# Scaled angle weights, x rounded on ScalarE, and half of the token weights split later

## The diff under test

The scale 1/(2 pi) of the angles moves from ScalarE's pass over each tile's angles into the angle weights `w_att`: ScalarE now casts a piece with the scale and also scales the raw piece in place, for the low part. The rounding of turned x (`xth`) moves from VectorE to ScalarE, where the first two stand ahead of the last evacuation of the attention stage. ScalarE's copy of turned x to `resid` moves behind the sine and cosine of its step. Of the eight pieces of `w_tokr`, four are split in the angle loop as before, and four behind it, on VectorE and GpSimd; TensorE starts the first half of mixing when four pieces are there, and the second when all eight are.

```diff
--- before.py
+++ after.py
@@ -64,6 +64,7 @@
 SCALE = 1.0 / np.sqrt(D)
 ROUND = float(3 << 22)
 TWO_PI = 2 * 3.1415925
+INV_TURN = float(1.0 / (2 * np.pi))
 
 
 HALF_R = TPB * CH
@@ -194,7 +195,6 @@
         theta_done = sem("theta_done")
         turns_done = sem("turns_done")
         rest_done = sem("rest_done")
-        scaled_done = sem("scaled_done")
         abs_done = sem("abs_done")
         sin_done = sem("sin_done")
         cos_done = sem("cos_done")
@@ -493,7 +493,7 @@
             over_pairs(pool, pair_step)
 
             def angle_step(n, s):
-                if not is_later(n, JOBS_WR):
+                if not is_later(n, JOBS_WR // 2):
                     lo("wr", n, J_WR + n, s)
                 if is_tile(n - 2):
                     pool.wait_ge(sin_done, n - 1)
@@ -507,6 +507,8 @@
 
             over_steps(pool, angle_step)
 
+            for n in range(JOBS_WR // 2, JOBS_WR):
+                lo("wr", n, J_WR + n, n % 2)
             for n in range(JOBS_WI):
                 lo("wi", n, J_WI + n, n % 2)
             for b in range(B):
@@ -568,6 +570,13 @@
                 act.activation(pt[h][0][0:COLS, :], turned(0), ACT.Copy).then_inc(pt_done, 1)
                 act.activation(pt[h][1][0:COLS, :], turned(1), ACT.Copy).then_inc(pt_done, 1)
 
+            def round_x(t, s):
+
+                act.wait_ge(xt_done, t + 1)
+                if t >= 2:
+                    act.wait_ge(theta_done, t - 1)
+                act.activation(by_k(xth[s][:, :]), turned_x(s), ACT.Copy).then_inc(xth_done, 1)
+
             def x_turned(t, s):
 
                 act.wait_ge(xtl_done, t + 1)
@@ -578,8 +587,10 @@
 
                 act.wait_ge(w_loaded[s], m * 16 + 16)
                 for high, _, first, cols, at_raw in pieces(stage, n):
-                    last = act.activation(high[:, ds(first, cols)], raw[s][:, at_raw:at_raw + cols], ACT.Copy)
-                last.then_inc(angle_w_hi, 1)
+                    act.activation(high[:, ds(first, cols)], raw[s][:, at_raw:at_raw + cols], ACT.Copy,
+                                   scale=INV_TURN)
+                    act.activation(raw[s][:, at_raw:at_raw + cols], raw[s][:, at_raw:at_raw + cols], ACT.Copy,
+                                   scale=INV_TURN).then_inc(angle_w_hi, 1)
 
             act.preload_act_table(ACT.Exp)
             exps((0, 0, 0), 0, 0)
@@ -592,6 +603,9 @@
                 exps(pair, 1, 1)
                 if more:
                     exps(after(pair), 0, 0)
+                else:
+                    round_x(0, 0)
+                    round_x(1, 1)
                 evacuate_turned(pair, 1)
                 if more:
                     exps(after(pair), 0, 1)
@@ -602,12 +616,8 @@
             x_turned(1, 1)
 
             def angle_step(n, s):
-                if is_tile(n - 1):
-                    act.wait_ge(theta_done, n)
-                    act.activation(angle_bank(1 - s), angle_bank(1 - s), ACT.Copy, scale=1.0 / (2 * np.pi)
-                                   ).then_inc(scaled_done, 1)
                 if is_tile(n + 1) and is_later(n, 1):
-                    x_turned(n + 1, 1 - s)
+                    round_x(n + 1, 1 - s)
                 if is_tile(n - 2):
                     act.wait_ge(rest_done, n - 1)
                     act.activation(rows(zi, n - 2, DM), ang[s][:, :], ACT.Sin, scale=-TWO_PI
@@ -619,6 +629,8 @@
 
                     act.activation(cosine(s), cosine(s), ACT.Sin, bias=consts[:, 0:1], scale=-TWO_PI
                                    ).then_inc(cos_done, 1)
+                if is_tile(n + 1) and is_later(n, 1):
+                    x_turned(n + 1, 1 - s)
                 if is_tile(n - 3):
                     act.wait_ge(zr_done, n - 2)
                     act.activation(rows(zh, n - 3, DM), zr[1 - s][:, :], ACT.Copy).then_inc(zrh_done, 1)
@@ -740,10 +752,6 @@
 
             def split_x(t, s):
 
-                dve.wait_ge(xt_done, t + 1)
-                if not (isinstance(t, int) and t < 2):
-                    dve.wait_ge(theta_done, t - 1)
-                dve.tensor_copy(by_k(xth[s][:, :]), turned_x(s)).then_inc(xth_done, 1)
                 dve.wait_ge(xth_done, t + 1)
                 dve.tensor_tensor(by_k(xtl[s][:, :]), turned_x(s), by_k(xth[s][:, :].bitcast(F32)),
                                   ALU.subtract).then_inc(xtl_done, 1)
@@ -797,13 +805,13 @@
                 if is_tile(n - 1):
 
                     a, w = angle_bank(1 - s), turns[1 - s][:, :]
-                    dve.wait_ge(scaled_done, n)
+                    dve.wait_ge(theta_done, n)
                     dve.tensor_scalar(w, a, ROUND, ROUND, ALU.add, ALU.subtract).then_inc(turns_done, 1)
                     dve.wait_ge(turns_done, n)
                     if is_later(n - 1, 2):
                         dve.wait_ge(abs_done, n - 2)
                     dve.tensor_tensor(ang[1 - s][:, :], w, a, ALU.subtract).then_inc(rest_done, 1)
-                if not is_later(n, JOBS_WR):
+                if not is_later(n, JOBS_WR // 2):
                     hi("wr", n, J_WR + n, s, (J_WR + n) // 2)
                 if is_tile(n - 3):
 
@@ -816,6 +824,8 @@
 
             over_steps(dve, angle_step)
 
+            for n in range(JOBS_WR // 2, JOBS_WR):
+                hi("wr", n, J_WR + n, n % 2, (J_WR + n) // 2)
             dve.wait_ge(resid_done, NT)
             for g in range(32):
                 c, k = g % 16 // KD, g % KD
@@ -1041,13 +1051,14 @@
             for part in range(2):
                 for b in range(B):
                     if part == 0:
-                        pe.wait_ge(w_lo, J_WI)
+                        pe.wait_ge(w_lo, J_WI if b else J_WR + JOBS_WR // 2)
                         pe.wait_ge(zrl_done, (b + 1) * TPB)
                     else:
                         pe.wait_ge(w_lo, J_CH)
                         pe.wait_ge(zil_done, (b + 1) * TPB)
                     if (part, b) == (0, 0):
                         mix(part, b, 0)
+                        pe.wait_ge(w_lo, J_WI)
                         mix(part, b, 1)
                     else:
                         with pe.Fori(0, 2) as h:
@@ -1068,7 +1079,7 @@
                                  ).then_inc(done, 1)
 
             pe.wait_ge(w_lo, J_IN)
-            pe.wait_ge(scaled_done, NT)
+            pe.wait_ge(rest_done, NT)
             wide_product(wch, wcl, uh, ul, 0, ul_done, (1, 2, 3), chan_used, chan_done)
             pe.wait_ge(w_lo, J_IN + KD)
             pe.wait_ge(mix_used, 32)
```

## What the kernel has to compute

```python
def _attn_ref(q, k, v):
    # 2 x 8 heads, 768 positions, head dim 64: scores in a window of 31 keys and against
    # the maxima of 24 blocks of 32 keys, softmax, weighted sum of v and of block means
    ...
def _moe_ref(x, w_theta, w_tok_r, w_tok_i, w_ch):      # x: 2 x 768 x 512
    theta = x @ w_theta
    cos_t, sin_t = (np.cos(theta), np.sin(theta))
    zr = x * cos_t
    zi = x * sin_t
    yr = np.einsum('ts,bsd->btd', w_tok_r, zr)
    yi = np.einsum('ts,bsd->btd', w_tok_i, zi)
    u = x + (yr + yi)
    return u + np.maximum(u @ w_ch, 0.0)
def _moe2_ref(...):
    # GELU(x @ w_in), half of it normalised and mixed over tokens by w_sg, gate, @ w_out, + x
    ...
def reference(...):
    x = _attn_ref(q, k, v)          # heads side by side: 2 x 768 x 512
    x = _moe_ref(x, ...)
    return _moe2_ref(x, ...)
```

## The kernel as it stood

| What | Value |
|---|---|
| Time, median of 3 runs | 396.12 us (394.06 to 396.92) |
| Profiled execution, its own time and its span | 396.28 us, span 394.5 us |
| Busy share of the span: PE, DVE, ACT, POOL | 93%, 48%, 35%, 52% |
| Busy from 80 to 90 us, of 10: PE, DVE, ACT, POOL | 8.97, 9.86, 8.10, 8.71 us |
| Busy from 130 to 140 us (mixing): PE, DVE, ACT, POOL | 10.00, 3.16, 3.24, 8.08 us |
| TensorE from 150 to 160 us | 60 matmuls in 10.00 us |
| First matmuls of angle tiles 4 to 11 start at | 80.31, 83.88, 88.22, 92.53, 96.83, 101.14, 104.37, 107.89 us |

### Its profile

The page is one execution under the profiler, slowest core; times in us unless marked ns, Lnnn a source line. Parts: engine busy times, 40 slices in busy tenths (PEclk is TensorE's granted clock), DMA queues, the critical chain, the costliest instruction groups (busy, mean ns, idle before and its releaser), DMA issues.

```text
span 394.5 us, 6806 instructions
## 1 busy us (share of the span) xinstructions
PE 368.1 (93%) x2606; PEld 325.4 (82%) x2606; DVE 188.7 (48%) x461; ACT 136.9 (35%) x274; POOL 204.1 (52%) x168
## 2 busy tenths in 40 slices
PE   7497867988899999999999999999999999999996
PEld 3376646876699999999998888888888999998885
DVE  2799867799954411222113752420237646234222
ACT  1399958487980110300011112321236501111000
POOL 2789852498987760542445757752008387332100
PEclk9579989999999999999999999999999999999999
DMA  8979954233102300011001111232000010000222
GB/s 259 343 215 330 259 121 115 82 91 112 40 2 80 108 27 0 0 52 57 0 0 54 55 53 61 59 96 80 0 0 2 0 37 18 0 0 28 106 80 106
DMA packets 13307, 30.85 MB, mean 78 GB/s; under 512 B 1632, under 2 KB 2912, under 8 KB 13280
## 3 DMA queue, kind: packets, MB, share of 16 engines
q1 hardware_dynamic: 13280, 30.48, 25.7%
HBM read 27.33 MB, written 3.15 MB: 77 GB/s over the span
## 4 chain that ended last, share of the span: by engine, by line
PE 79%; DVE 11%; DMA 5%; issue 2%; POOL 1%; SPq 1%; ACT 1%; DVEq 0%; POOLq 0%
PE ps L906 75%; DMA vs<-v_win 3%; DMA vt<-v_t 2%; DVE probs L714 2%; PE ps L962 2%; DVE turns L801 1%; DVE wrh L674 1%; DVE xth L746 1%; DVE xtl L748 1%; DVE zr L814 1%; PE ps L943 1%; PE ps L925 1%; DVE x_nat L736 1%; POOL vtree L450 1%; SPq L343 1%
## 5 line engine op out<-in xcount | busy, mean ns | idle before, releaser
L825 DVE TENSOR_TENSOR resid<-resid,ps 128x384 f32<-128x384 f32 x32 | 17.7, 552 | 60.5 <-PE ps L906 60.5
L559 ACT ACTIVATE probs<-probs,negmax 128x120 f32<-128x120 f32 x96 | 30.2, 390 | 14.4 <-DVE negmax L714 14.4
L539 POOL TENSOR_TENSOR vnl<-vraw,vnh x12 | 16.9, 1444 | 34.2 <-ACT vnh L661 34.2
L906 PE MATMUL ps<-wrh,zl 128*128 128x384 f32 (+1 forms) x96 | 32.1, 334 | 0.0
L906 PE MATMUL ps<-wsh,vnl 128*128 128x384 f32 (+1 forms) x96 | 32.1, 334 | 0.0
L906 PE MATMUL ps<-wrh,zh 128*128 128x384 f32 (+1 forms) x96 | 32.1, 334 | 0.0
L906 PE MATMUL ps<-wsh,vnh 128*128 128x384 f32 (+1 forms) x96 | 32.1, 334 | 0.0
L906 PE MATMUL ps<-wrl,zh 128*128 128x384 f32 (+1 forms) x96 | 32.1, 334 | 0.0
L906 PE MATMUL ps<-wsl,vnh 128*128 128x384 f32 (+1 forms) x96 | 32.1, 334 | 0.0
L906 PE MATMUL ps<-wih,zh 128*128 x96 | 32.1, 334 | 0.0
L906 PE MATMUL ps<-wil,zh 128*128 x96 | 32.1, 334 | 0.0
(11 more groups left out here) (118 smaller groups left out, 1036.8 us busy)
## 6 DMA issues: line engine op xcount, KB each, us to landing
vs<-v_win SPq DMA_DIRECT2D x8, 585.0 KB, 7.6
kt<-k_t SPq DMA_DIRECT2D x8, 400.0 KB, 6.5
qs<-q_t SPq DMA_DIRECT2D x8, 384.0 KB, 6.2
vt<-v_t SPq DMA_DIRECT2D x8, 384.0 KB, 6.6
out<-resid SPq DMA_DIRECT2D x12, 256.0 KB, 2.0
raw<-w_tokr SPq DMA_DIRECT2D x8, 288.0 KB, 2.8
raw<-w_toki SPq DMA_DIRECT2D x6, 384.0 KB, 3.1
raw<-w_sg SPq DMA_DIRECT2D x8, 288.0 KB, 2.9
```

What stands on the lines that cost most here:

```text
L539: pool.tensor_tensor(rows(vnl[b], j, DM), rows(vraw[b], j, DM), rows(vnh[b], j, DM).bitcast(F32), ALU.subtract).then_inc(vnl_done, 1)
L559: last = act.activation(p, p, ACT.Exp, bias=negmax[s][:, j:j + 1], scale=-1.0)
L825: dve.tensor_tensor(resid_tile(k, c), resid_tile(k, c), ps[:, 4 + k, 0:CH], ALU.add).then_inc(mix_used, 1)
L906: last = pe.matmul(dst, a, b, start=n == 0, stop=n == len(every) - 1)
```

## Measured

Slower: a run takes 1.3% more time than it did.

The changed kernel takes 400.13 us (median, 399.71 to 401.87), against 395.09 us (393.86 to 396.92) for the kernel before on the same chip: a ratio of 1.0132, 95% interval 1.0075 to 1.0189. It is slower by about 5 us. Every ratio here leaves out the runs that took over 1.5% longer than the fastest of their kernel (two of 25 of the kernel before and one in each of the first two experiments); the medians take in all runs.

The account below looks back on a forecast made before the run. VectorE was taken to bind the angle stage before; after, a ring through ScalarE and VectorE, then TensorE's wait in mixing for late token weights. 396.1 + 4.2 gives 400.3 us, range 397 to 403.5.

Parts of the forecast that it names:

- a loss of 4.2: Whole kernel: 4.2 us added to 396.1, with TensorE waiting some 4 us in mixing and nothing later giving it back.
- The main cause: Mixing: the last token-weight pieces are ready only near 127 us, while the first half ends about 122.6, so TensorE waits.
- The angle stage gains almost nothing.: Angle stage: despite work taken off VectorE, angle matmuls end near 110.5 us, as before.
- a ring of waits through two in-order engines: Angle loop, ScalarE and VectorE: each step waits around both engines, 3.8 us per step for seven steps from the fifth.
- The first angle tile is delayed by 0.5 us.: Start of angle stage: two roundings of x on ScalarE and a second operation per angle weight delay it about 0.5 us.
- The pieces come too late.: Behind the angle loop: postponed token-weight jobs start after GpSimd's last `zl`, near 119 us, and end at 127 us.
- The first half of mixing lasts 12.0 us.: Mixing on TensorE: the first half is 72 matmuls, 12.0 us, ending about 122.6 us.
- The wait is the whole loss.: Between mixing halves: TensorE waits some 4 us, nothing later gives it back, and the sum adds 4.2 us.

Follow-up runs that it names:

- the first two experiments: Changed kernel with six token-weight pieces split in the angle loop and two behind, 395.84 us; changed kernel with all eight in the loop, 397.13 us.

## Afterwards

### Why the forecast was right, and the term it left out

The forecast was 400.3 us, from 396.1 and a loss of 4.2; the kernel took 400.13 us, and 395.09 before, a loss of 5.04. That the two totals lie within 0.2 us is luck: the start was taken 1.0 us too high and the loss 0.8 us too low. The main cause is the one that was named: four of the eight pieces of the token weights, moved behind the angle loop, are not ready when TensorE has done the first half of mixing. In the profiled execution TensorE waited 4.2 us for the last of them and then ran at half clock; the stretch of the first two mixing halves (72 matmuls each) took 31.98 us instead of 25.44. With only two pieces left behind the loop it took 25.44 us again, and the kernel 395.84 us, level with the 396.04 us of the kernel before. Point by point:

- **The angle stage gains almost nothing.** This was forecast from a ring of waits through two in-order engines: ScalarE rounds x, VectorE makes `xtl`, `turns`, `ang` and `zr`, ScalarE rounds `zr`, and only then the next x. Durations from the profile before gave 3.8 us per tile; the tiles came every 3.79 to 3.80 us. The stage went from 43.24 to 42.49 us. That the order did this, and not the amount of work, was shown by moving ScalarE's rounding of `zr` one step later, behind the next rounding of x: the tiles then came every 3.23 us and the stage took 38.06 us. The page "TensorE: Matmul & The Clock Gate" of the Trainium skill (the table at its head) says that ScalarE's and VectorE's queues are strictly first in, first out; this trace agrees, since ScalarE sat idle 0.46 us per tile at the rounding of `zr`, with the next rounding of x behind it.
- **The first angle tile is delayed by 0.5 us.** From the first turning of x to the first angle matmul it took 3.66 us before and 4.18 after, and 4.12 to 4.55 in the profiles of all five kernels that have the change. Right, or a little low; the whole kernel's time cannot show it, as attention varies by more between runs.
- **The pieces come too late.** The forecast was that the last piece is ready 16.5 us behind the last angle matmuls (127 against 110.5). It was 16.8 (124.33 against 107.53). The row was GpSimd's last `zl`, two low parts, a load of 3.04 us, a cast and a low part, one behind the other; the load can only start when a raw buffer is given back.
- **The first half of mixing lasts 12.0 us.** It lasted 12.5: 72 matmuls at 0.174 us. The term came from 60 matmuls counted in a stretch of 10 us, and such a count takes in those that reach over its edges: at 0.174 us only 57.5 start in it. Both ends of the wait came later than forecast, by 0.3 and 0.5 us, so the wait itself, forecast as some 4 us, came out at 4.2 to 4.3.
- **The wait is the whole loss.** This was the step that failed: the sum had no term for the clock. TensorE's granted clock fell from 1.00 to 0.50 of 2.4 GHz, to 1.2 GHz, during the wait, and stayed there for over 4 us of matmuls. With spare matmuls in the wait the clock stayed at 1.00 and the stretch took 2.06 us less in the profile; the whole time of that kernel, 400.79 us, did not fall with it, in four runs that spread over 4.6 us. The Trainium skill states the two clocks on the page "TensorE: Matmul & The Clock Gate", in Part 1, on the clock gate: 1.2 GHz after idling and 2.4 GHz after work. The trace agrees, with 0.50 in the windows from 124 to 128 us and 1.00 from 130 us on.

Two terms that the sum put at nothing partly cancelled: the angle stage gave 0.75 us back, and the half clock cost about 2.1. With -0.75 us in the angle stage and +6.54 in mixing, the two stages give +5.8 us, and the medians of the whole kernel gave +5.0, with a range of runs of 3 us on the side of before. What stays open is how much of the 0.8 us between them belongs to attention: in the profiles of the kernel before, the changed one and its four variants, the first angle matmul came between 64.65 and 67.48 us, while all that follows the first mixing halves took 258.29 to 258.37 us in each.

What the change meant to buy was not there to be had at that price. To take four casts out of the loop saved 2.05 us (44.54 to 42.49 us for the angle stage, with everything else of the change in place), and their place behind it cost 6.54. The rest of the change cost the angle stage 1.30 us (43.24 to 44.54 us with all eight pieces in the loop), so that only 0.75 us of the 2.05 showed.

### What to carry to other kernels

When work moves from one in-order engine to another, follow the ring that this closes: if A's next step waits behind something that needs B, and B's step needs A's, the sum around the ring is the pace, however idle both are (here 3.8 us per tile, with ScalarE idle for 0.46 us of it at one instruction and VectorE for 1.18). Work that is put off to "the next stage" must be laid out as a chain with its loads and buffers, and held against the exact moment of need. A wait of a busy TensorE costs more than its length where the granted clock falls in it (here 6.5 us for a wait of 4.3).

### What was unexpected in the hardware

The half clock lasted longer than the wait that brought it on: behind 4.2 us of waiting, 14 matmuls went at the low clock, from 124.37 to 129.00 us, 0.33 us each instead of 0.174. That is 14 x 0.16 = 2.2 us, and the run with the wait filled gave 2.06 back. With ScalarE's rounding of `zr` moved, a wait of 4.26 us was followed by 16 such matmuls, and the stretch took 0.40 us more than in the changed kernel.

The cast of a piece on VectorE took 0.45 us where GpSimd was idle, and 1.15 to 1.18 us in the loop before and behind the loop after, where GpSimd ran beside it. In the loop before, the three long casts that started at 83.65, 87.99 and 92.30 us each ended 0.31 to 0.33 us after the subtraction that GpSimd was in the middle of, and so did one of 0.60 us with six pieces in the loop, which started nearer to that end. The page "SBUF — State Buffer" of the Trainium skill (section "Who interferes with whom") says that VectorE and GpSimd share a pair of ports under an exclusive lock, which a cast can need; the durations and these ends agree with that, and no run here tried it by itself.
